# Building the token lists of a two-expert mixture one pass at a time instead of in one table

**Profile.** One profiled execution on the slowest core, in us unless ns is written; L12 is line 12 of the kernel. 1 busy time (PEld: TensorE's weight loads), 2 busy tenths in 40 slices (PEclk: granted clock), 3 DMA queues, 4 the chain that ended last, 5 costly groups with the idle time before them and its releaser, 6 DMA issues.

```text
span 844.2 us, 15574 instructions
## 1 busy us (share of the span) xinstructions
PE 745.6 (88%) x5820; PEld 703.7 (83%) x5821; DVE 419.9 (50%) x992; ACT 267.8 (32%) x532; POOL 139.7 (17%) x130
## 2 busy tenths in 40 slices
PE   4999997459999999999981699999999999999990
PEld 3898997359889899899981589999999999999990
DVE  4444543893775855842038533535354536363411
ACT  2555653012223122212351033333433434343210
POOL 3000000010211202102000110505050505050402
PEclk9999999559999999999995579999999999999996
DMA  9940101052451642539561123546463636350402
GB/s 223 250 176 26 40 15 41 2 220 79 159 215 30 233 168 72 219 118 358 217 180 40 40 66 111 150 140 146 134 154 121 164 113 176 109 117 0 79 0 36
DMA packets 49271, 104.18 MB, mean 123 GB/s; under 512 B 19952, under 2 KB 22000, under 8 KB 49216
## 3 DMA queue, kind: packets, MB, share of 16 engines
q1 hardware_dynamic: 40096, 79.98, 28.7%
q0 software_dynamic: 9120, 23.45, 11.8%
HBM read 87.64 MB, written 16.30 MB: 123 GB/s over the span
## 4 chain that ended last, share of the span: by engine, by line
PE 81%; DVE 11%; issue 3%; ACT 2%; DMA 1%; POOL 1%; POOLq 0%; DVEq 0%; SPq 0%; ACTq 0%
PE PS L787 12%; PE PS L789 12%; PE PS L788 11%; PE PS L695 11%; PE PS L707 6%; PE PS L525 4%; PE PS L488 4%; DVE arena L1229 3%; PE PS L505 3%; PE PS L822 3%; DVE LISTED L1209 2%; PE PS L643 2%; PE PS L815 2%; PE PS L854 2%; PE PS L719 1%
## 5 line engine op out<-in xcount | busy, mean ns | idle before, releaser
L695 PE MATMUL PS<-XTm,W 128*128 128x192 f32 x512 | 98.1, 340 | 1.5 <-ACT XTm L933 0.8
L454 POOL DMA_INDIRECT out<-YO,TOKEN x32 | 55.3, 1727 | 240.5 <-DVE YO L1421 233.1
L787 PE MATMUL PS<-XH,WS_A 128*128 128x416 f32 x256 | 91.9, 359 | 3.4 <-issue 2.0
L789 PE MATMUL PS<-XH,WS_A 128*128 128x416 f32 x256 | 91.3, 357 | 0.0
L707 PE MATMUL PS<-HTm,W 128*128 128x192 f32 x512 | 89.7, 330 | 1.4 <-issue 1.4
L787 PE MATMUL PS<-HH,WS_A 128*128 128x416 f32 x256 | 90.6, 354 | 0.0
L788 PE MATMUL PS<-XL,WS_A 128*128 128x416 f32 x256 | 90.5, 353 | 0.0
L789 PE MATMUL PS<-HH,WS_B 128*128 128x416 f32 x256 | 90.3, 353 | 0.0
L788 PE MATMUL PS<-HL,WS_A 128*128 128x416 f32 x256 | 89.4, 349 | 0.0
L695 PEld LDWEIGHTS PS<-XTm,W 128*128 128x128 f32 x512 | 84.2, 194 | 2.1 <-issue 1.9
L707 PEld LDWEIGHTS PS<-HTm,W 128*128 128x128 f32 x512 | 82.5, 190 | 2.3 <-issue 2.2
(11 more groups left out here) (235 smaller groups left out, 1262.5 us busy)
## 6 DMA issues: line engine op xcount, KB each, us to landing
W<-in_moe_w SPq DMA_DIRECT2D x16, 2048.0 KB, 12.2
W<-in_moe_w SPq DMA_DIRECT2D x64, 512.0 KB, 3.8
routed_rows<-X SPq DMA_DIRECT2D x12, 260.0 KB, 2.1
arena<-in_v SPq DMA_DIRECT2D x12, 256.0 KB, 6.1
out<-ZERO POOLq DMA_DIRECT2D x1, 3072.0 KB, 11.9
arena<-in_q SPq DMA_DIRECT2D x2, 1024.0 KB, 7.8
arena<-in_k SPq DMA_DIRECT2D x2, 1024.0 KB, 8.7
arena<-in_q SPq DMA_DIRECT2D x2, 512.0 KB, 5.1
```

Source lines behind the costliest of these rows:

```text
L454: pool.indirect_dma_start(out, bass.IndirectOffsetOnAxis(ap=TOKEN[0:rows, g:g + 1], axis=0), YO[0:rows, g, :], None, bounds_check=N - 1, o ...
L695: ins = pe.matmul(bank(2 + f % 2, CAP), W[:, k % 2, f // 2, col], XTm[:, c, :], start=(c == 0), stop=(c == KD - 1))
L787: pe.matmul(acc, w_high, high, start=first, stop=False)
L789: return pe.matmul(acc, w_low, high, start=False, stop=last)
```

**Starting point.**

- runs: 846.97 us median (846.12 to 861.89)
- profiled execution, its own time: 845.86 us
- its span: 844.2 us
- busy: PE, DVE, ACT, POOL: 745.6 (88%), 419.9 (50%), 267.8 (32%), 139.7 us (17%)
- one pass, 577 to 618 us: PE, DVE busy: 40.72, 19.46 of 41.00 us, granted clock 1.00
- 450 to 498 us: granted clock: 0.50 to 0.56
- one L1010 on ACT, one L1299 on DVE, one L1294 on DVE: 518, 592, 1,220 ns

**Computes.**

```python
def _moe2_ref(x, w_gate, w_noise, noise, w1, w2):          # x: 1536 x 512, 8 experts, hidden 1024
    noisy_logits = x @ w_gate + np.log1p(np.exp(x @ w_noise)) * noise
    top2 = np.argpartition(-noisy_logits, 2, axis=1)[:, :2]
    top2_l = np.take_along_axis(noisy_logits, top2, axis=1)
    top2_w = np.exp(top2_l - top2_l.max(-1, keepdims=True))
    top2_w /= top2_w.sum(-1, keepdims=True) + 1e-09
    out = np.zeros((N, D))
    for e in range(8):
        for k in range(2):
            mask = top2[:, k] == e
            h = np.maximum(x[mask] @ w1[e], 0.0)
            out[mask] += top2_w[mask, k, None] * (h @ w2[e])
```

**Change tried.** In place of the table over all passes, a list of one pass's tokens and weights is made: the first from expert 0's column of the ranks, before the control tables; each later one inside the pass before it. `SLOT` holds the rank per token and expert, or 4096 where the expert isn't picked; `OFF` holds the offset of each pass. The one-hot operands are bf16, the token number is in two bf16 parts and the weight in three. A list costs 16 matmuls (`pick_rows`), in a pass ahead of hidden step 6. The first pass's four gathers have a semaphore each, and their rows are turned group by group into four banks. The first weight conversion 7 and the last row copies of ScalarE are moved behind the start of the route.

```diff
+            def pick_rows(b, turn, values):
+                pe.wait_ge(sm["picked"], turn)
+                for n in range(G):
+                    ins = pe.matmul(PS[:, b, LIST_AT:LIST_AT + 5 * NG].rearrange("p (t v) -> p t v", v=5)[:, :, values], LOH[:, n, :],
+                                    TVAL[:, n, :, values], start=(n == 0), stop=(n == G - 1), skip_group_check=True)
+                ins.then_inc(sm["picked_ps"], 1)
+            pick_rows(PICK_BANK, 1, slice(0, 2))
+            pick_rows(PICK_BANK, 2, slice(2, 5))
...
+                    if f == KF - 2:
+                        pick_rows(0, t + 3, slice(0, 5))
                     hidden(f, NP).then_inc(sm["h2_ps"], 1)
...
-            pe.wait_ge(sm["gath"], 16 * NG)
-            for k in range(KD):
-                if k >= 2:
-                    pe.wait_ge(sm["x2low"], k - 1)
-                turn_gathered(k)
+            for g, done in enumerate([sm["xg0"], sm["xg1"], sm["xg2"], sm["xg3"]]):
+                rows = rows_of(g)
+                pe.wait_ge(done, 16)
+                for k in range(KD):
+                    ins = pe.transpose(PS[:, FIRST_BANKS[k], g * P:g * P + rows], XG[0:rows, g, k * P:(k + 1) * P],
+                                       ident[0:rows, 0:rows])
...
-                job_rows(k)
-            convert(7, 16)
+                if k < E - 1:
+                    job_rows(k)
             act.wait_ge(sm["l2_out"], E)
             act.activation(R2[0][:], L2[:, :, E:2 * E], ACT.Exp).then_inc(sm["expz"], 1)
             act.wait_ge(sm["route_u"], 1)
             act.activation(R2[2][:], R2[1][:], ACT.Ln).then_inc(sm["lnu"], 1)
+            job_rows(E - 1)
+            convert(7, 16)
...
-            for j in range(8):
+            for j in range(7):
                 convert(j, j + 1)
...
             dve.wait_ge(sm["rank"], 1)
+            link(dve.scalar_tensor_tensor(out=SLOT[:].rearrange("p g e -> p (g e)"), in0=PS[0:HC, 2, 0:G * E], scalar=-ABSENT,
+                                          in1=MB[:].rearrange("p g e -> p (g e)"), op0=ALU.add, op1=ALU.mult))
+            def find_places(slots, offset, link):
+                link(dve.tensor_scalar(POSI[:, 0, :], flat(slots), offset, None, ALU.add))
+                dve.tensor_scalar(POSI[:, 1, :], POSI[:, 0, :], P - 1, None, ALU.bitwise_and)
+                link(dve.tensor_scalar(POSI[:, 2, :], POSI[:, 0, :], P.bit_length() - 1, None, ALU.logical_shift_right))
+                link(dve.tensor_copy(PLACE[:], POSI[:, 1:3, :]))
+            def pick_lanes(part, n):
+                return dve.tensor_tensor(LOH[:, part], mid(lanes[:], n), bc(PLACE[:, 0, part], P), ALU.is_equal)
+            def pick_tiles(link):
+                link(dve.tensor_tensor(TOH[:], mid(tiles[:, 0:NG], G), bc(PLACE[:, 1, :], NG), ALU.is_equal))
+            def pick_values(part, of, n):
+                return dve.tensor_tensor(TVAL[:, :, :, part], TOH[:].rearrange("p g (t o) -> p g t o", o=1).broadcast_to([HC, G, NG, n]),
+                                         of.broadcast_to([HC, G, NG, n]), ALU.mult)
+            def next_rows(b, turn, link):
+                dve.wait_ge(sm["picked_ps"], turn)
+                dve.sem_inc(sm["dve_held"], 1)
+                link(dve.tensor_reduce(TTF[:], found(b)[:, :, 0:2], AX.X, ALU.add))
+                return dve.tensor_scalar(NEXT_ROW[:], TTF[:], float(NOWHERE), float(N - 1), ALU.add, ALU.min)
...
+            find_places(SLOT[:, :, 0:1], ABSENT, link)
+            pick_lanes(slice(0, G), G)
+            pick_tiles(link)
+            pick_values(slice(0, 2), tokens_of(), 2).then_inc(sm["picked"], 1)
...
+            next_rows(PICK_BANK, 1, link).then_inc(sm["next_row"], 1)
+            next_tokens(slice(0, NG))
...
+            pick_values(slice(2, 5), WPART[:, :, 0:1, :], 3).then_inc(sm["picked"], 1)
...
-            for n in range(0, 2 * G, TSTEP):
-                part = slice(n, n + TSTEP)
-                link(dve.tensor_tensor(TOH[:, part], mid(tiles[:, 0:NG * PASSES], TSTEP), bc(TILE[:, part], NG * PASSES), ALU.is_equal))
-                dve.tensor_tensor(LOH[:, part], mid(lanes[:], TSTEP), bc(LANE[:, part], P), ALU.is_equal)
...
+            next_weights(PICK_BANK, slice(0, NG))
+            convert(7, 8)
...
-            def one_pass(t, ex, more):
-                dve.tensor_copy(NEXT_ROW[:], TROW[:, ds(t * NG + NG, NG)]).then_inc(sm["next_row"], 1)
+            def one_pass(t, ex, following, more):
                 for f in range(KF):
                     hidden_low(f, NP, sm["h2high"], t * KF + f + 1, sm["h2low"])
                     if more and f % 2:
                         convert(f // 2, ex * 8 + 8 + f // 2 + 1)
+                    if f == 0:
+                        find_places(SLOT[:, :, ds(following, 1)], OFF[:, ds(t + 1, 1)], link_pass)
+                    if f == 2:
+                        pick_lanes(slice(0, G // 2), G // 2)
+                    if f == 4:
+                        pick_lanes(slice(G // 2, G), G // 2)
+                        pick_tiles(link_pass)
+                        pick_values(slice(0, 2), tokens_of(), 2)
+                        pick_values(slice(2, 5), WPART[:, :, ds(following, 1), :], 3).then_inc(sm["picked"], 1)
+                    if f == 5:
+                        after = ds(t * NG + NG, NG)
+                        next_rows(0, t + 3, link_pass)
+                        next_weights(0, after)
+                        next_tokens(after).then_inc(sm["next_row"], 1)
```

More of the change, by code:

```diff
@@ L41, in build @@
     LIST_AT = 448
+    ABSENT = 4096.0
     SINK = 32
@@ L113, in build @@
         MB = sb("MB", [HC, G, E], BF16)
-        VALS = sb("VALS", [HC, 2 * G, 2])
         TOKI = sb("TOKI", [HC, G], I32)
[L116 to L119, removed]
+        TOKV = sb("TOKV", [HC, G, 2], BF16)
+        SLOT = sb("SLOT", [HC, G, E])
+        WPART = sb("WPART", [HC, G, E, 3], BF16)
+        POSI = sb("POSI", [HC, 3, G], I32)
+        PLACE = sb("PLACE", [HC, 2, G])
+        TOH = sb("TOH", [HC, G, NG], BF16)
+        TVAL = sb("TVAL", [HC, G, NG, 5], BF16)
+        OFF = sb("OFF", [HC, PASSES + 1])
         CNT = sb("CNT", [HC, E])
@@ L126, in build @@
         tiles = sb("tiles", [HC, GM])
-        C3 = sb("C3", [1, PASSES + 1, E])
-        C2 = sb("C2", [1, PASSES + 1])
+        C3 = sb("C3", [HC, PASSES + 1, E])
+        BEGUN = sb("BEGUN", [HC, PASSES + 1, E])
+        C2 = sb("C2", [HC, PASSES + 1])
         EXP_T = sb("EXP_T", [1, PASSES + 1], I32)
@@ L134, in build @@
         COUNTS = sb("COUNTS", [1, 1], I32)
-        TROW = sb("TROW", [P, GM], I32)
+        TTF = sb("TTF", [P, NG])
         TTOK = sb("TTOK", [P, GM], I32)
@@ L202, in build @@
         HL = placed("HL", BLOCKS_AT + 8 * UNIT + KF * NP, KF, NP, dt=F32R)
+        LOH = placed("LOH", BLOCKS_AT + 8 * UNIT + 2 * KF * NP, G, P, parts=HC, dt=BF16)
         YT = placed("YT", XE_AT, KD, NP)
@@ L221, in build @@
             xe0 xe1 wa0 wa1 wb0 wb1 toki stage0 stage1 stage2 stage3 stage4 stage5 stage6 stage7 whigh wlow x1_ps x1_out
-            h1_ps h1_out y1_ps y1_out l2_ps l2_out r1_ps r1_out x2w expz lnu expd route_u route_d route_m rank table tab_ps rows
+            h1_ps h1_out y1_ps y1_out l2_ps l2_out r1_ps r1_out x2w expz lnu expd route_u route_d route_m rank picked picked_ps dve_pass xg0 xg1 xg2 xg3
             next_row token ctl gath x2_ps x2high x2low h2_ps h2high h2low y2_ps y2_out r2_ps yo yscat""".split()
@@ L269, in build @@
         V_BANKS = (0, 2, 3)
+        FIRST_BANKS = (0, 1, 6, 7)
+        PICK_BANK = 5
+        PASS_LINKS = 5
         PHASES = E - 1
@@ L428, in _, with gather @@
             pool.wait_ge(sm["yscat"], 16)
-            def gather(index):
+            def gather(done):
                 for g in range(NG):
                     rows = rows_of(g)
[L433 to L437, removed]
+                    pool.indirect_dma_start(XG[0:rows, g, :], None, x2, bass.IndirectOffsetOnAxis(ap=NEXT_ROW[0:rows, g:g + 1], axis=0))\
+                        .then_inc(done[g], 16)
+            pool.wait_ge(sm["next_row"], 1)
+            gather([sm["xg0"], sm["xg1"], sm["xg2"], sm["xg3"]])
             pool.wait_ge(sm["ctl"], 1)
@@ L443, in _ @@
                     pool.sem_inc(sm["pool_held"], 1)
-                    pool.wait_ge(sm["next_row"], t + 1)
+                    pool.wait_ge(sm["next_row"], t + 2)
                     pool.sem_inc(sm["pool_held"], 1)
-                    gather(NEXT_ROW)
+                    gather([sm["gath"]] * NG)
                     pool.wait_ge(sm["token"], t + 1)
@@ L457, in _ @@
             passes = pool.value_load(COUNTS[0:1, 0:1], min_val=0, max_val=PASSES)
-            pool.wait_ge(sm["gath"], passes * 16 * NG + 16 * NG)
+            pool.wait_ge(sm["gath"], passes * 16 * NG)
             pool.wait_ge(sm["yscat"], passes * 16 * NG + 16)
@@ L1016, in one_pass @@
                     if d % 2:
-                        gathered_high(d - 1, t + 1)
-                        gathered_high(d, t + 1)
```

(71 more changed lines are left out.)

29 lines of the change are left out of this document (12 added, 17 removed).

**Predicted.** The passes were taken as bound by TensorE (busy 40.72 of 41 us), with a serial stretch ahead of them. 847 - 22.4 (ahead of the passes) + 17 (inside them) gave about 841.5 us, range 831 to 852.

**Effect.** The kernel now needs 5.1% more time.

The changed kernel takes 889.68 us (885.57 to 898.81, four runs) against 847.60 us: 1.051 of the time before, 95% interval 1.046 to 1.057. The profiled execution took 889.5 us, its span is 887.8 us. Some executions of every kernel run some 1.5 to 2.5% longer than its fastest, so medians here are over all executions and ratios over the faster ones alone. The stretch of attention, which no version here touches, varies between executions: over all traces the first gather comes at 177.6 to 193.0 us, and at 179.5 and 193.0 us in two executions of one kernel.

What follows compares the result with a forecast made beforehand.

Steps and rivals of the forecast that it cites:

- The change acts only on the stretch ahead of the passes and on the passes: Whole kernel: the change acts on the serial stretch ahead of the expert passes (-22.4 us) and on the passes (+17 us).
- the first mixture's term: First mixture: the prediction names no change there; its sum holds only -22.4 us ahead of the passes and +17 us inside.
- Route and first list: Ahead of the passes: earlier route and shorter first list ready the rows 20.4 us earlier; with 2 us from turning, -22.4 us.
- the turning: Last landing to first product: turning each group as it lands into four banks leaves about 4 of 6.1 us, 2 us saved.
- the 16 matmuls of the list: First list, ahead of the passes: 16 bf16 matmuls at the low clock take about 1.6 us.
- the 3.9 us: Ahead of the passes: moving the last weight conversion behind the route starts the route about 3.9 us earlier.
- 2.1 us a pass: Inside the 8 passes: list matmuls and TensorE's stand at the picks add 2.1 us a pass, +17 us.
- The stand at the picks: Inside each pass: the list's operands are ready 1.3 us after TensorE has ended step 5 and stands at the picks.
- the 16 matmuls: Inside each pass: the list's 16 bf16 matmuls on TensorE take about 0.8 us.
- The rival that was named: Passes: gathers land late beside weight loads, TensorE waits 3 us more a pass at low clock, 868 us; slower by over 2%: 0.08.

**Why the prediction was wrong.**

The forecast was 841.5 us and no difference beyond 2%; the measured time is 889.68 us, 5.1% slower. The main cause is one instruction that the forecast didn't price, because it lies in a stage that it took as untouched. For each of the eight experts VectorE now also copies four token numbers a lane from PSUM to bf16, 0.16 us, unwaited, between the reduction and the conversion that releases GpSimd's row gather. With it, in six of the eight experts' steps, the first gather takes 6.7 to 7.2 us on GpSimd and not 1.5 to 1.65, TensorE waits for the rows and then runs for a while at its lower clock, and the first mixture takes 307.0 us instead of 259.7. Of these 47.3 us, 27.1 are TensorE standing still; 20.2 are the same 2,605 matmuls at a mean granted clock of 0.87 instead of 0.98. That copy alone, put into the kernel before, gave 889.85 us; the change without it (the numbers split once behind the last list) gave 839.07 us, and 842.32 us when timed, 0.992 of the time before (0.986 to 0.997).

- **The change acts only on the stretch ahead of the passes and on the passes.** This premise of the forecast is the step that failed: the first mixture's term was put at nothing without a reason, and measured 47.3 us. The diff has a line in the helper for the token numbers, which runs inside the first mixture. By its own duration it costs at most 8 x 0.16 us, 1.3 us, and that is the trap: its price wasn't its duration but where it stood in VectorE's instruction stream.
- **The mechanism.** GpSimd has to issue the gather while VectorE runs eight comparisons without a wait. With one instruction (the conversion) unwaited ahead of them, the gather's 1.49 us are about the 0.6 us to the end of the first comparison plus the 0.93 us that a gather takes when VectorE is quiet. With two or three ahead of them it ends only about 0.8 us after VectorE has come to its first wait, behind the comparisons and the tensor operation that follows them (229.70 to 230.48 us). A wait between copy and conversion, nothing else changed, brought 1.49 us back (845.01 us); a wait between conversion and comparisons gave 1.62 us; an unrelated SBUF copy in either place brought 7.2 us back; the changed kernel's addresses in the kernel before left 1.49 us. That the two engines meet at a port of SBUF is not shown by these runs; the Trainium skill states it (SBUF — State Buffer, "Who interferes with whom"): a two-port operation of VectorE and GpSimd exclude each other, and the one that issues first keeps the pair "for the whole instruction". The 1.49 us agree with that. The 7.2 us don't follow from it, since eight instruction ends pass by. What hands the access on between instructions, and why one instruction ahead is harmless and two are not, stays open, the more so as the second gather of the same pair got in within an unwaited row (1.86 us in all).
- **Route and first list, -22.4 us forecast.** Measured -24.2 us from the last logits to the first pass (51.15 to 26.93). The route starts 3.9 us earlier, the first list is ready 14.8 us after the route's start instead of 32.9, and the turning saves 1.8 us. This step was right; most of the small error is the 16 matmuls of the list, put at 1.6 us and 0.61. But the 3.9 us are not a thing by themselves: the earlier route alone, in the kernel before, moved the first pass by only 2.0 us. There the late conversion ran beside the gathers (0.33 us), and the 512 KB weight load that its end lets start ran beside their landing (4.29 us instead of 2.84). In the changed kernel the conversion starts at 510.63, after the last gather's issue, and the load at 511.9, as the rows have landed.
- **2.1 us a pass forecast.** Measured 2.5 us (41.25 to 43.75). The stand at the picks was put at 1.3 us and costs 1.1 (with the picks one hidden step later the passes are 42.65 us apart); the 16 matmuls were put at 0.8 us and cost 0.5 (41.75 us a pass with picks and no wait). A third term was missing: VectorE reads the following expert's number at the head of the pass, its first low part comes 4.8 us into the pass and not 3.6, and TensorE waits about 0.7 us for it at hidden step 2. The kernel without any lists kept that cost (42.1 us), and with the read moved behind the low part of step 0 it went (42.65 to 41.75, 0.9 us).
- **The rival that was named: gathers that land late in each pass, TensorE waiting and falling to its low clock, 868 us.** It did not happen in the passes: the waits show none of TensorE for them, not even with the picks a step later. The same chain of events, a late gather, a wait and the low clock, took the time in the first mixture, for which the forecast had nothing.

In sum: +1.8 us before the first gather, +47.3 in the first mixture, -24.2 to the first pass, +18.7 in the passes make the 43.6 us between the two spans. The +1.8 us are within the variation of attention. Without the first mixture's part the forecast of 841.5 us stands within 1 us of the timed 842.32. That closeness is partly luck: two small errors of opposite sign cancel in part (1.8 us too little gained ahead of the passes, 0.4 us a pass too little lost in them).

**What to carry to other kernels.**

Read a diff for every stage in which one of its lines runs, and price a small instruction by what it stands between, not by its duration. Above all, look at what VectorE runs, without a wait, around the moment at which GpSimd must issue a gather. If a GpSimd DMA suddenly takes several times its time while all else is the same, put a wait of VectorE ahead of the long row or take the small instruction out of it: both cost next to nothing here and gave back 42 to 48 us of the first mixture. Count what a late gather costs twice: the time that TensorE stands still, and the lower clock behind it, which was 20.2 of the 47.3 us here. When a conversion or another release of a buffer is moved, ask which load it lets start and what that runs beside. An engine's reading of a value from memory at the head of a loop body delays its first work there; read it where the engine has slack.

**What was not expected of the hardware.**

A gather issued by GpSimd takes 0.93 us beside a quiet VectorE, 1.49 us (0.6 us waited) beside a row of comparisons with one unwaited instruction ahead of it, and 7.2 us with two or three: 7.21 to 7.24 us in each of five equal steps, with the change's own copy and with an unrelated SBUF copy in its place. This first gather of a step ended only after VectorE had stopped at a wait. The second one of the same step did not need such a stop: it took 1.86 us within an unwaited row.
